# Linear attention with routed experts: TensorE's middle attention steps as a loop of three turns

## The edit

TensorE's slots 0 to 5 stay unrolled, slots 6 to 32 become an engine loop of three turns of nine slots (two batches), and slots 33 to 42 stay unrolled. Within the loop the counts that semaphores are awaited for come from registers, and after groups of such waits TensorE raises a semaphore of its own (`pe_turn`). The logits and ranks of the first two groups stand in the loop under a branch on the turn. Since nine is odd, the buffers of `outs` and `qp` are chosen by the step's place within its turn, so that steps 8 and 9, 17 and 18, 26 and 27 share one buffer; their waits are for one step earlier. The other engines keep their unrolled programs.

```diff
         def outs(o):
-            return ps[:, 4 + 2 * (o % 2):6 + 2 * (o % 2), :]...
+            slot = o % J % 2
+            return ps[:, 4 + 2 * slot:6 + 2 * slot, :]...
 # ScalarE, packing q
-                    wait(act, pe_qt, s - 1)
+                    wait(act, pe_qt, s if s % J == 0 else s - 1)
...
-                    made = qp[:, s % 2].rearrange(...)
+                    made = qp[:, s % J % 2].rearrange(...)
 # TensorE
+            def settled(p):
+                if not isinstance(p, int):
+                    pe.sem_inc(pe_turn, 1)
+
-            def kv_products(b, hp1):
+            def kv_products(p, b, hp1):
                 if hp1 == 0:
-                    wait(pe, m_kept, b)
-                    pe.wait_ge(k_in[b % 2], 16 * (b // 2 + 1))
-                    pe.wait_ge(v_in[b % 2], 16 * (b // 2 + 1))
+                    wait(pe, m_kept, 2 * p + b)
+                    pe.wait_ge(k_in[b % 2], 16 * (p + b // 2 + 1))
+                    pe.wait_ge(v_in[b % 2], 16 * (p + b // 2 + 1))
+                    settled(p)
...
+            def attend(p, c):
+                if c >= LAG_OUT:
+                    u = c - LAG_OUT
+                    o = J * p + u
+                    pe.wait_ge(m_kept, 2 * p + (2 * u + 1) // J + 1)
+                    wait(pe, x_normed, 2 * o if u % J == 0 else 2 * (o - 1))
                     pe.wait_ge(qt_kept, o + 1)
+                    settled(p)
...
-                                    last = mm(ps[R * n:R * n + R, 4 + 2 * (o % 2) + hp0, ...],
-                                              qT[rows, o % 3, ...], kvx[rows, b % 2, hp1, n, :], ...)
+                                    last = mm(ps[R * n:R * n + R, 4 + 2 * (u % J % 2) + hp0, ...],
+                                              qT[rows, u % 3, ...], kvx[rows, b % 2, hp1, n, :], ...)
...
-            for hp1 in range(2):
-                kv_products(0, hp1)
-            for s in range(SLOTS):
...
+            TURNS = (T // (2 * J)) - 1
+            BEFORE = LAG_OUT + LAG_OUT
+            for hp1 in range(2):
+                kv_products(0, 0, hp1)
+            for c in range(BEFORE):
+                attend(0, c)
+            with pe.Fori(0, TURNS) as p:
+                for c in range(BEFORE, BEFORE + J):
+                    attend(p, c)
+                    for g in range(LAST - 1):
+                        for lag, stage in ((LAG_LG, logits), (LAG_RANK, ranks)):
+                            if (ENDS[g] + lag - BEFORE) % J == c - BEFORE:
+                                with pe.If(p == (ENDS[g] + lag - BEFORE) // J):
+                                    stage(g)
+            for s in range(BEFORE + J * TURNS, SLOTS):
+                o = s - LAG_OUT
+                if o < S:
+                    attend(TURNS, s - J * TURNS)
...
```

More of the change, by code:

```diff
@@ L368, in moe_program @@
         to_made, seat_in = sem("to_made"), sem("seat_in")
-        turn = sem("turn")
+        turn, pe_turn = sem("turn"), sem("pe_turn")
         gate_in = [sem(f"gate_in{n}") for n in range(2)]
@@ L405, in outs @@
         def outs(o):
-            return ps[:, 4 + 2 * (o % 2):6 + 2 * (o % 2), :].rearrange("p b (h c) -> p (b h) c", h=2)[:, :, 0:2 * KX].rearrange("p h (j c) -> p h j c", j=2)
+            slot = o % J % 2
+            return ps[:, 4 + 2 * slot:6 + 2 * slot, :].rearrange("p b (h c) -> p (b h) c", h=2)[:, :, 0:2 * KX].rearrange("p h (j c) -> p h j c", j=2)
         def logit_cols(g):
@@ L772, in _ @@
                             act.wait_ge(q_in[b % 2], 16 * (b // 2 + 1))
-                    made = qp[:, s % 2].rearrange("p j (h d) -> p j h d", h=PAIRS)
+                    made = qp[:, s % J % 2].rearrange("p j (h d) -> p j h d", h=PAIRS)
                     if 2 * s // J == (2 * s + 1) // J:
@@ L1558, in down, with first_of @@
                 last.then_inc(pe_y, 1)
-            for hp1 in range(2):
-                kv_products(0, hp1)
-            for s in range(SLOTS):
[L1563 to L1566, removed]
+            def first_of(p, c):
+                b = BEGIN.index(c) if c in BEGIN else BATCH
+                return b if not isinstance(p, int) or 2 * p + b < BATCH else BATCH
+            def attend(p, c):
[4 more added lines that the diff above has]
+                    wait(pe, x_normed, 2 * o if u % J == 0 else 2 * (o - 1))
                     pe.wait_ge(qt_kept, o + 1)
+                    settled(p)
                     for jj in range(2):
-                        b = (2 * o + jj) // J
+                        b = (2 * u + jj) // J
                         for hp1 in range(2):
@@ L1573, in _ @@
                                     rows = slice(DH * hp0, DH * hp0 + DH)
-                                    last = mm(ps[R * n:R * n + R, 4 + 2 * (o % 2) + hp0, 256 * hp1 + KX * jj:256 * hp1 + KX * jj + KX],
-                                              qT[rows, o % 3, 2 * jj + hp1, R * n:R * n + R], kvx[rows, b % 2, hp1, n, :], start=True, stop=True)
+                                    last = mm(ps[R * n:R * n + R, 4 + 2 * (u % J % 2) + hp0, 256 * hp1 + KX * jj:256 * hp1 + KX * jj + KX],
+                                              qT[rows, u % 3, 2 * jj + hp1, R * n:R * n + R], kvx[rows, b % 2, hp1, n, :], start=True, stop=True)
                     last.then_inc(pe_out, 1)
[L1577 to L1580, removed]
+                b = first_of(p, c)
+                if 0 < b < BATCH:
+                    kv_products(p, b, 1)
+                b = first_of(p, c - 2)
+                if b < BATCH:
                     if b == 0:
                         pe.wait_ge(const_made, 5)
-                    pe.wait_ge(kvt_kept, b + 1)
+                    pe.wait_ge(kvt_kept, 2 * p + b + 1)
+                    settled(p)
                     for hp1 in range(2):
@@ L1589, in _ @@
                     last.then_inc(pe_m, 1)
-                o = s - LAG_T
-                if 0 <= o < S:
-                    if o == 0:
+                u = c - LAG_T
+                o = J * p + u
+                if u >= 0 and (not isinstance(p, int) or o < S):
+                    if u == 0 and isinstance(p, int) and p == 0:
                         pe.wait_ge(const_made, 1)
@@ L1598, in _ @@
                             at = 128 * (2 * jj + hp1)
-                            last = nc.tensor.transpose(ps[:, 2, at:at + 128], qp[:, o % 2, jj, 128 * hp1:128 * hp1 + 128], ident[:])
+                            last = nc.tensor.transpose(ps[:, 2, at:at + 128], qp[:, u % J % 2, jj, 128 * hp1:128 * hp1 + 128], ident[:])
                     last.then_inc(pe_qt, 1)
[L1601 to L1604, removed]
+                b = first_of(p, c + 1)
+                if 0 < b < BATCH:
+                    kv_products(p, b, 0)
+                b = first_of(p, c - 1)
+                if b < BATCH:
                     if b == 0:
                         pe.wait_ge(const_made, 1)
-                    pe.wait_ge(kv_kept, 2 * (b + 1))
+                    pe.wait_ge(kv_kept, 2 * (2 * p + b + 1))
                     for hp1 in range(2):
@@ L1610, in _, with logits @@
                     last.then_inc(pe_kvt, 1)
-                if s == SOON_AT:
[L1612 to L1620, removed]
+            def logits(g):
+                m = GROUPS[g][1]
+                if ENDS[g] + LAG_LG > SOON_AT:
+                    pe.wait_ge(soon_made, 2)
+                pe.wait_ge(lgh_made, ENDS[g] + 1)
+                wait(pe, off_made, g)
+                for hp in range(PAIRS):
+                    last = mm(ps[:, 3, logit_cols(g)], fold[:], lgh[:, g % 2, hp, 0:m].rearrange("p j e -> p (j e)"), start=(hp == 0), stop=(hp == PAIRS - 1))
+                last.then_inc(pe_lg, 1)
@@ new lines, in ranks @@
+            def ranks(g):
+                pe.wait_ge(cnt_made, g + 1)
+                wait(pe, acc_made, g)
+                if g in (CLOSE, LAST):
+                    mm(ps[:, 3, TOTAL], ones[:], r_cnt[0:R], start=True, stop=False)
+                    mm(ps[:, 3, TOTAL], ones[:], acc[0:R], start=False, stop=True)
+                mm(ps[:, 3, RANK], tri[:], r_cnt[0:R], start=True, stop=False)
+                mm(ps[:, 3, RANK], ones[:], acc[0:R], start=False, stop=True).then_inc(pe_rank, 1)
@@ new lines, in soon_products @@
+            def soon_products():
+                pe.wait_ge(off_made, CLOSE + 1)
+                pe.wait_ge(hot_soon_made, 1)
+                pe.wait_ge(hot_made, CLOSE + 1)
+                pe.wait_ge(last_hot_made, 1)
+                pe.wait_ge(acc_made, CLOSE + 1)
+                for k in range(SOON_K):
+                    for part in range(2):
+                        last = mm(ps[:, 3, SOON_LIST], hot[:, k, part], hot_soon[:, k], start=(k == 0 and part == 0), stop=(k == SOON_K - 1 and part == 1))
+                last.then_inc(pe_soon, 1)
@@ L1621, in _ @@
+            for s in range(BEFORE + J * TURNS, SLOTS):
+                o = s - LAG_OUT
+                if o < S:
+                    attend(TURNS, s - J * TURNS)
```

(4 more changed lines are left out.)

## The computation

```python
# attention, 8 batches x 8 heads x 576 tokens x 64
kv  = einsum('bhsd,bhse->bhde', k, v)
out = einsum('bhsd,bhde->bhse', q, kv)
x   = out / sqrt(mean(out*out, -1) + 1e-6) * g_norm      # -> 4608 rows of 512
# eight experts, each token goes to its best one
logits = x @ w_gate + modality_bias[modality_id]
e_idx  = argmax(logits, axis=1);  gate_w = softmax(logits)[e_idx]
x = gate_w * (relu(x @ w1[e_idx]) @ w2[e_idx])           # 512 -> 1024 -> 512
# gated layer
out = (sigmoid(x @ w_gate2) * (x @ w_val2)) @ w_out2     # 512 -> 1536 -> 512
```

## The kernel as it stood

| what | value |
|---|---|
| time, median of 3 runs | 1460.73 us (1458.27 to 1464.31) |
| span of the profiled execution | 1464.1 us |
| busy, TensorE matmul / weight load | 1377.7 us (94%), 8290 / 1133.1 us (77%), 8291 instructions |
| busy, VectorE / ScalarE / GpSimd | 905.3 / 444.3 / 297.8 us |
| instruction queue q8 | 51 packets, 0.84 MB |
| instruction queue q14 | 31 packets, 0.25 MB |

### One profiled run, no edit

How to read it: one execution, slowest core, us unless ns; L and a number is a source line. 1 busy time by engine, 2 the same in 40 slices (tenths; PEclk the granted TensorE clock), 3 DMA queues, 4 the chain that set the end, 5 groups by cost and what they waited for, 6 DMA issues and landing times.

```text
span 1464.1 us, 25176 instructions
## 1 busy us (share of the span) xinstructions
PE 1377.7 (94%) x8290; PEld 1133.1 (77%) x8291; DVE 905.3 (62%) x1525; ACT 444.3 (30%) x768; POOL 297.8 (20%) x354
## 2 busy tenths in 40 slices
PE   4677789999999999999999999999999999999997
PEld 4566678878888888777788888888888888888886
DVE  3667876777577775466765556555665556655551
ACT  3665222223222223244422124222232222321231
POOL 0054445444444443222010001100001000010011
PEclk9978799999999999999999999999999999999999
DMA  9993366767567766389975441744408444044420
GB/s 347 335 331 121 105 175 192 230 193 216 160 182 212 206 178 173 122 273 337 340 192 184 148 149 49 210 178 151 154 27 234 153 150 165 14 180 151 151 80 29
DMA packets 132434, 262.69 MB, mean 179 GB/s; under 512 B 20200, under 2 KB 85736, under 8 KB 126208
## 3 DMA queue, kind: packets, MB, share of 16 engines
q1 hardware_dynamic: 72928, 200.20, 41.0%
q10 hardware_dynamic: 48224, 31.71, 8.4%
q0 software_dynamic: 11200, 29.69, 6.2%
HBM read 179.44 MB, written 51.73 MB: 158 GB/s over the span
## 4 chain that ended last, share of the span: by engine, by line
PE 76%; DVE 7%; issue 6%; DMA 5%; ACT 2%; DVEq 2%; ACTq 1%; SPq 0%; another core or an unknown queue 0%; POOL 0%; POOLq 0%
PE ps L1715 31%; PE ps L1695 17%; PE ps L1557 10%; PE ps L1543 10%; PE ps L1685 2%; PE ps L1574 1%; PE ps L1523 1%; DMA mixes<-mix 1%; DMA vt<-in_v 1%; PE ps L1599 1%; DVE ew L1042 1%; DVEq L1307 1%; DMA wraw<-in_moe_w_out 1%; PE ps L1727 1%; DVE ht L1223 1%
## 5 line engine op out<-in xcount | busy, mean ns | idle before, releaser
L1715 PE MATMUL ps<-a_hi,st 128*128 128x512 f32 x1344 | 421.5, 389 | 0.7 <-DVE u L1460 0.5
L1715 PEld LDWEIGHTS ps<-a_hi,st 128*128 128x128 f32 x1344 | 252.4, 188 | 53.9 <-DVE a_lo L1418 0.9
L1695 PE MATMUL ps<-wo,shi 128*128 128x512 f32 x816 | 255.6, 395 | 6.4 <-DVE slo L1427 5.6
L1715 PE MATMUL ps<-a_lo,st 128*128 128x512 f32 x672 | 261.4, 389 | 0.0
L1543 PE MATMUL ps<-ew,xhi 128*128 (+1 forms) x640 | 202.8, 399 | 5.0 <-DVE xlo L1148 5.0
L1557 PE MATMUL ps<-ew,hhi 128*128 (+1 forms) x640 | 200.8, 396 | 5.4 <-DVE hlo L1230 5.3
L1695 PEld LDWEIGHTS ps<-wo,shi 128*128 128x128 f32 x816 | 154.3, 190 | 43.1 <-DVE slo L1427 5.4
L740 POOL DMA_INDIRECT out<-ot,out_tok x36 | 35.9, 998 | 722.1 <-ACT ot L910 716.9
L1695 PE MATMUL ps<-wo,slo 128*128 128x512 f32 x408 | 161.5, 396 | 0.0
L1543 PEld LDWEIGHTS ps<-ew,xhi 128*128 128x128 f32 x640 | 122.9, 193 | 31.7 <-issue 6.3
L1557 PEld LDWEIGHTS ps<-ew,hhi 128*128 128x128 f32 x640 | 121.9, 191 | 32.5 <-issue 7.1
(11 more groups left out here) (242 smaller groups left out, 1829.8 us busy)
## 6 DMA issues: line engine op xcount, KB each, us to landing
st<-mixes SPq DMA_DIRECT2D x48, 1792.0 KB
raw<-in_moe_w SPq DMA_DIRECT2D x64, 512.0 KB
hq<-h ACTq DMA_DIRECT2D x160, 128.0 KB
mixes<-mix SPq DMA_DIRECT2D x24, 512.0 KB, 8.4
xg<-xs ACTq DMA_DIRECT2D x146, 64.0 KB
kt<-in_k SPq DMA_DIRECT2D x8, 1152.0 KB, 9.8
vt<-in_v SPq DMA_DIRECT2D x8, 1152.0 KB, 12.8
qt<-in_q SPq DMA_DIRECT2D x8, 1152.0 KB, 8.6
```

Of the source, the lines that this page charges most:

```text
L1695: last = mm(ps[:, 4 + m, :], s[:, rows], wo[f // 2][:, w, f % 2], start=(f == 0 and w == 0 and s is shi[slot]), stop=(f == GC - 1 and s is ...
L1715: last = mm(bank_of(f, idx), st[f % 2][:, at:at + 128], x[:, idx, k, :], start=(k == 0 and w == 0 and x is a_hi), stop=(k == 1 and w == 1))
```

## Forecast, written ahead of the run

It took TensorE, busy nearly all the time behind the attention part, as the bound. Register waits 7 us, branches and loop ends 9, boundaries 9, less 10 for fetching catching up, made about 15 us: 1475 us, range 1456 to 1500.

## Measured

Slower: a run takes 0.85% more time than it did.

The kernel with the loop took 1474.09 us (median; 1471.86 to 1477.0) against 1461.2 us before: a ratio of 1.0085, with a 95% interval of 1.0065 to 1.0105. The profiled execution took 1471.5 us, 7.4 us more than the profiled one of before. A profile is a single execution, so whether a kernel is slower is judged by the ratios of the medians; the traces serve to find where the time goes.

A forecast was written before the change was run, and what follows sets the result against it.

The forecast's parts named there:

- The boundaries: Attention loop, three boundaries: each ninth step awaits normalised rows of the step just before; some 3 us each, 9 us.
- "Issue" read as code fetching: Attention part: TensorE idles 29 us ahead of three large groups for its own instruction stream.
- the prediction's strongest case for a gain: Body kept, two of three turns without issue gaps, half of 29 us gone: about 1448 us; faster by over 0.5%: 0.15.
- The body fetched again each turn: TensorE's loop: a body of some 1,380 records, about four packets, is fetched each turn, with a gap at each jump.
- Register waits and branches at 7 and 9 us: TensorE's loop: register waits in 27 steps add 7 us; twelve branches and three loop ends, half counted, add 9 us.
- 10 us taken back: Attention loop: stretches in which TensorE waits let code fetching catch up, taking 10 us off the added costs.
- Almost whole to the end: Behind the attention part TensorE is nearly always busy, so that part's loss or gain should reach the end almost whole.

## Review

### Why the sum came out right and most of its terms did not

**The main cause.** The change costs 0.85%, 12 us of 1461, since a turn of the loop has nine attention steps, an odd number: at three boundaries two neighbouring steps write the same pair of PSUM banks. The products of steps 9, 18 and 27 then wait for the normalised rows of the step just before: 4.21, 3.41 and 7.05 us in the looped kernel, against 1.44, 0.20 and none before. This sharing put into the unrolled kernel, with no loop, made it 0.74% slower (0.45 to 1.03), 10.8 us; the output pair alone 0.53% (0.35 to 0.72), 7.8 us; the buffer of packed q alone 0.09% (−0.06 to 0.23), nothing that can be told. What the loop itself adds or saves lies within the intervals.

The granted clock does not explain the loss. Its share from 40 to 80 us fell from 0.87 to 0.74, and the three large groups were busy 3.1 us longer (92.8 against 89.7). In an execution with the packed-q buffer alone shared the share was 0.80 and they were busy 4.5 us longer, yet it took 1460.47 us, no more than the kernel before.

**The boundaries: right mechanism, and right in size as a sum.** The prediction gave 3 us to each of three boundaries, 9 us. Measured as TensorE's lag behind the kernel before, the first two added 2.83 and 2.34 us. The third added 7.69 us at step 27, but only 3.0 us were left two steps on. That makes 8.1 us, and the unrolled kernel with the output pair alone lost 7.8 (5.1 to 10.5).

The estimate from the mean step does not see what else the waited-for engine has to do, and at the third boundary this matters. Ahead of the rows of step 26 VectorE works off the placement of a routing group. In the looped kernel's trace (VectorE: start us, length, line, operation; lines between are left out):

```profile
124.55 0.17 DVE L1088 TENSOR_TENSOR r_off<-ps,r_prev 128x8 f32<-128x8 f32 x1 [0.23 <-PE ps L1649]
...
128.19 2.28 DVE L486 TENSOR_SCALAR hot<-across,spot_r,seat_part 128x128 bf16<-128x128 f32 x8
130.29 0.18 DVE L1159 RECIPROCAL rstd<-rms 128x8 f32<-128x8 f32 x1
130.53 0.23 DVE L1165 TENSOR_TENSOR lgh<-ps,rstd 128x64 f32<-128x64 f32 x1
130.67 0.75 DVE L1171 TENSOR_TENSOR xb<-ps,rstd 128x256 f32<-128x256 f32 x2
```

From 124.55 to 130.29 us that is 5.7 us, and step 27 starts at 131.56, right behind the rows. In the kernel before, step 27 needed only the rows of step 25, which VectorE had written ahead of the placement; there step 28 waited for the rows of step 26 (VectorE's row, then TensorE's):

```profile
124.62 0.74 DVE L1170 TENSOR_TENSOR xb<-ps,rstd 128x256 f32<-128x256 f32 x2
...
125.46 1.24 PE L1574 MATMUL ps<-kvx,qT 64*64 64x72 f32 x32 [3.22 <-issue]
```

So the sharing moved a wait that was there one step forward, and only the difference is its price. With the placement moved behind these rows in the looped kernel the wait of step 27 fell to 1.42 us, but the time did not fall by anything that can be told (1473.06 us, 1.0069 against 1.0085).

**"Issue" read as code fetching: wrong.** The prediction took 29 us of issue time ahead of three groups for TensorE's own instruction stream. About half of it was waiting for rows under another name. The step whose products come at 132.35 us in the kernel before, first VectorE's row, then TensorE's:

```profile
131.50 0.75 DVE L1170 TENSOR_TENSOR xb<-ps,rstd 128x256 f32<-128x256 f32 x2
...
132.35 0.73 PE L1574 MATMUL ps<-kvx,qT 64*64 64x72 f32 x32 [0.96 <-issue]
```

and the same step in the looped kernel:

```profile
140.29 0.74 DVE L1171 TENSOR_TENSOR xb<-ps,rstd 128x256 f32<-128x256 f32 x2
...
141.13 0.73 PE L1588 MATMUL ps<-kvx,qT 64*64 64x72 f32 x32 [0.96 <-DVE xb L1171]
```

Both gaps are 0.96 us and both end 0.10 us behind the rows; only the label differs. In the kernel before, 14.5 of the 17.4 us of issue time ahead of the products end like this, 0.10 to 0.28 us behind the rows of two steps earlier, and so do 4.6 of the 4.9 us put down to ScalarE: TensorE waited 19.1 us for rows before the change and waits 27.7 us in the looped kernel. The unrolled kernel with the sharing shows it outright, for there the added waits of 3.19, 3.41 and 7.39 us carry the label "issue". The other 2.9 us stand inside groups of products (1.33 us is the longest), where the program awaits nothing; there code that had not arrived is the likely reason, and the loop has no such gap in its second and third turn. This was not the limit: TensorE still waited for ScalarE's and VectorE's chain from products to rows. So the prediction's strongest case for a gain, 1448 us if the body was kept, had its condition met and still did not come about.

**The body fetched again each turn: wrong.** The prediction expected this, since no row showed a body of some four packets being kept. In the second and third turn one instruction packet passed, where the unrolled kernel took eleven for the same work. The body is a little smaller than predicted: the transposes are one matmul record each and not two, a turn runs some 1,325 matmul and load records, and the body with both turns' branches holds some 1,350. With the products written twice, some 1,930 records by the same count, 22 packets passed in those turns, and gaps of 8.40 and 7.06 us stood at the jumps. The Trainium skill (Runtime: NRT & Kernel Launch, Instruction fetch mechanics) gives TensorE 128 KiB for code, 2,048 instructions, refilled in blocks of 16 KiB. The packets agree (50 with 0.82 MB, 16 KB each), and so does the body that was kept; the one that was not would pass 2,048 only with its branches and register instructions, which were not counted. The same section's remark that the buffer is two blocks and that a jump out of them must fetch does not fit the body of the change, over five such blocks by its records.

**Register waits and branches at 7 and 9 us, and 10 us taken back: not seen.** No run shows the 0.2 to 0.3 us a step for register waits or the 10 us that fetching was to catch up. The kernel with the loop (1.0085) and the unrolled one with the same sharing (1.0074) differ by about 1.6 us, inside their intervals. Where products inside the loop wait for rows, they start 0.14 to 0.17 us behind them, and 0.10 to 0.11 in unrolled code; at the two jumps it is 0.24, where the kernel before shows 0.11 and 0.28. In the second and third turn no other gap stands at a jump, and at a branch only the waits for counts that the kernel before has too. Of the 3.0 us of lag at step 8, 2.3 arise in the first turn; that its code must be fetched is the likely reason, but was not tested. From step 18 to 26 the loop takes back 2.4 us, 2.0 of them where the kernel before has a gap of 1.83 us inside a group of k'v products.

**"Almost whole to the end": only roughly.** Of 9.3 us of lag at the first expert matmul, 6.7 were left at 300 us (304.37 us against 297.68, where a wait for VectorE ends) and 5.3 at the gated layer's first long wait (672.87 us against 667.53); in the profiled pair the end came 7.4 us later. With the placement moved behind the rows, 4.7 us gained at the first expert matmul gave no time that can be told; in its trace 3.4 us of them went between 300 and 672 us, with 1.2 us more of waiting for VectorE and a stretch of lower granted clock (0.91 against 1.00). Two of the 7.4 us arise late: in the gated layer's loop the kernel before took 3 instruction packets from 1000 to 1250 us and the looped kernel 11, with a gap of 1.6 us labelled "issue". Why the same loop took more packets in one than in the other (only the code ahead of it differs) was not tried.

So the forecast of 15 us (1475 us) was near the measured 12 to 13 (1474.09 us) since its boundary term, 9 us, held (8.1 by the lag, 7.8 by the output pair alone). Its other terms stood for costs that no run shows, 16 us added and 10 taken back; that they left only 6 us was luck.

### What to carry to other kernels

Before rolling a stream of alternating buffers into a loop, count the steps of a turn: an odd count makes two neighbours share a buffer once a turn, and that step then waits for the whole chain from write to release, with whatever else the releasing engine does at that point. Subtract what the next steps already waited for the same release: of 7.69 us at one boundary 3.0 us were new. Before removing an "issue" gap, look at what the other engines finish just ahead of its end; if a buffer's release ends there every time, the gap is a wait and will still be there without the code fetch. And a loop's turns are cheap only while its body is kept (1 packet in two turns here, against 22 with the products doubled), so count its records before doubling code under a branch.

### What the runs showed of the hardware beyond that

A TensorE body of some 1,350 matmul and load records ran its second and third turn with one 16 KB instruction packet, and one of some 1,930 needed 22. A loop late in the program took more instruction packets when only code ahead of it had changed: 11 in the same 250 us in the looped kernel, with the placement moved or not, and 3 in the kernel before and in the three unrolled ones with shared buffers.
